# The first half batch of a gated scan, run in pieces of 128 tokens

### Which function is being tuned?

```python
# q, k, v, a_re, a_im: (4, 8, 768, 48)
mag = np.sqrt(a_re * a_re + a_im * a_im)
scale = np.minimum(mag, 0.999) / (mag + 1e-06)
a_re_n, a_im_n = (a_re * scale, a_im * scale)
for t in range(S):
    S_re, S_im = ar * S_re - ai * S_im + kv, ar * S_im + ai * S_re   # kv: outer product of k[t], v[t]
    y[:, :, t] = np.einsum('bhd,bhde->bhe', q[:, :, t], S_re)
# then, on x = y as (4, 768, 384):
theta = x @ w_theta; y = w_tok_r @ (x * cos(theta)) + w_tok_i @ (x * sin(theta)); u = x + y
x = u + relu(u @ w_ch)
out = (sigmoid(causal_conv5(x, conv_w)) * (x @ w_val)) @ w_out
```

### What does the change do?

For the first half batch, gates, angles, sums, sines and products are computed chunk by chunk (`piece(t, r, j)` is chunk j of the half where j is given). The products, six for each chunk, are spread over VectorE and GpSimd by `first_product`. Each engine's opening and its first slot become one list, `first`, in a new order, with the same work for the rest. Sines and cosines have semaphores of their own, the sums of the first half's logarithms use other banks, the first half's gates are loaded in six transfers, and the loads of q, k and v come in another order. ScalarE switches tables eleven times in `first`.

```diff
+        g_first = [sem(f"g_first{j}") for j in range(CP - 1)] + g_in[0:1]
...
-        sin_done = sem("sin_done")
+        sin_done, cos_done = sem("sin_done"), sem("cos_done")
         q_prod, k_prod = sem("q_prod"), sem("k_prod")
+        q_first = [sem(f"q_first{j}") for j in range(CP - 1)] + [q_prod]
+        k_first = [sem(f"k_first{j}") for j in range(CP - 1)] + [k_prod]
...
-        def phase1(before, slot):
-
-            before()
-            slot(0, 0, (0, 1), (1, 0))
+        def piece(t, r, j):
+
+            return part(t, r) if j is None else chunk(t, r * CP + j)
+
+        def steps_of(b, r, j=None):
+
+            return PARTS * b + r + CP if j is None else j + 1
+
+        def first_product(eng, ops, of_k, j, step):
+
+            t, done, decay = ((qq, q_first, ta), (kk, k_first, tb))[of_k]
+            if step == 0:
+                eng.wait_ge(q_in[0], 32)
+                eng.wait_ge(e_done, 2 * j + 1 + of_k)
+            else:
+                eng.wait_ge(done[j], step)
+                eng.wait_ge((sin_done, cos_done)[step - 1], j + 1)
+            hs = slice(j * H, (j + 1) * H)
+            ops.tensor_tensor(t[:, hs, 1 if step == 1 else 0, :], t[:, hs, 0, :], one((decay, re, im)[step], j),
+                              ALU.mult).then_inc(done[j], 1)
+
+        def phase1(first, slot):
+
+            first()
             slot(0, 1, (1, 0), (1, 1))
             yield
...
-            return (bG, bT[0], bT[1])[j] if is_first(b, r) else bG
+            return (bG, bY, bA[1])[j] if is_first(b, r) else bG
...
-                if c % CP == 0 and j % 2 == 0:
+                if not later(b) and c < CP and j % 2 == 0:
+                    pe.wait_ge((q_first, k_first)[j // 2][c], 3)
+                elif c % CP == 0 and j % 2 == 0:
                     pe.wait_ge((q_prod, k_prod)[j // 2], (PARTS * b + c // CP) * 3 + 3)
...
-            def before():
+            def first():
                 pe.wait_ge(const, 6)
                 cumulate_angles(0, 0, 0)
                 cumulate_angles(0, 0, 1)
-                for j in range(CP):
-                    cumulate_logs(0, 0, j)
+                cumulate_logs(0, 0, 0)
+                cumulate_logs(0, 0, 1)
                 cumulate_angles(0, 0, 2)
+                cumulate_logs(0, 0, 2)
+                transposes(0, 0, 0)
+                cumulate_angles(0, 1, 0)
+                transposes(0, 0, 1)
+                transposes(0, 0, 2)
+                state_step(0, 0)
                 chunk_decays(0, 0)
-                for j in range(4):
-                    transposes(0, 0, j)
+                cumulate_angles(0, 1, 1)
+                cumulate_logs(0, 1, 0)
+                scores(0, 0, 0)
+                transposes(0, 0, 3)
+                cumulate_angles(0, 1, 2)
+                transposes(0, 1, 0)
+                cumulate_logs(0, 1, 1)
+                transposes(0, 1, 1)
+                transposes(0, 1, 2)
+                scores(0, 0, 1)
+                cumulate_logs(0, 1, 2)
...
+                state_step(0, 2)
+                transposes(0, 3, 3)
+                outputs(0, 2, 0)
+                outputs(0, 2, 1)
...
+            def log_re(b, r, j=None):
+                act.wait_ge(g_in[r] if j is None else g_first[j], b * 32 + 32)
+                nc.scalar.activation(piece(ta, r, j), piece(re, r, j), ACT.Ln).then_inc(lr_done, 1)
+
+            def inverse_re(b, r, j=None):
+
+                act.wait_ge(lr_done, steps_of(b, r, j))
+                if j is None:
+                    act.wait_ge(rmin_done, PARTS * b + r + 1)
+                nc.scalar.activation(piece(re if j is None else tb, r, j), piece(ta, r, j), ACT.Exp,
+                                     scale=-1.0).then_inc(rd_done, 1)
...
+            def sine(b, r, j=None):
+                act.wait_ge(abs_done, steps_of(b, r, j))
+                if j is not None and j + 1 < CP:
+                    act.wait_ge(frac_done, j + 2)
+                elif r == 0:
                     act.wait_ge(carry_done, b + 1)
-                nc.scalar.activation(part(re, r), part(re, r), ACT.Sin, scale=-TURN).then_inc(sin_done, 1)
...
+                nc.scalar.activation(piece(re, r, j), piece(re, r, j), ACT.Sin, scale=-TURN).then_inc(sin_done, 1)
+
+            def cosine(b, r, j=None):
+                act.wait_ge(abs_done, steps_of(b, r, j))
+                nc.scalar.activation(piece(im, r, j), piece(im, r, j), ACT.Sin, scale=-TURN,
+                                     bias=bias[:, 0:1]).then_inc(cos_done, 1)
...
-            def before():
+            def first():
+
+                gate_tables()
                 act.wait_ge(const, 6)
-
+                log_re(0, 0, 0)
+                inverse_re(0, 0, 0)
+                log_re(0, 0, 1)
+                inverse_re(0, 0, 1)
+                log_re(0, 0, 2)
+                inverse_re(0, 0, 2)
+                log_tangent(0, 0, 0)
+                angle_tables()
+                angle(0, 0, 0)
+                angle(0, 0, 1)
                 gate_tables()
-                log_re(0, 0)
-                inverse_re(0, 0)
+                log_tangent(0, 0, 1)
+                log_tangent(0, 0, 2)
+                inverse_magnitude(0, 0, 0)
+                log_denominator(0, 0, 0)
+                inverse_magnitude(0, 0, 1)
+                inverse_magnitude(0, 0, 2)
+                log_denominator(0, 0, 1)
                 log_re(0, 1)
+                absolutes(0, 0, 0)
+                inverse_re(0, 1)
+                log_denominator(0, 0, 2)
+                decays(0, 0, 0)
+                decays(0, 0, 1)
                 angle_tables()
-                angle(0, 0)
-                gate_tables()
-                log_tangent(0, 0)
-                inverse_magnitude(0, 0)
-                log_denominator(0, 0)
-                inverse_re(0, 1)
-                for j in range(CP):
-                    decays(0, 0, j)
-                log_tangent(0, 1)
-                angle_tables()
-                absolutes(0, 0)
-                sine(0, 0)
-                cosine(0, 0)
-                for j in range(2):
-                    copy_q(0, 0, j)
-                copy_k(0, 0, 1)
+                angle(0, 0, 2)
+                sine(0, 0, 0)
+                absolutes(0, 0, 1)
+                cosine(0, 0, 0)
                 angle(0, 1)
                 gate_tables()
+                log_tangent(0, 1)
+                decays(0, 0, 2)
+                copy_q(0, 0, 0)
+                inverse_magnitude(0, 1)
+                absolutes(0, 0, 2)
+                log_denominator(0, 1)
+                angle_tables()
+                sine(0, 0, 1)
+                sine(0, 0, 2)
+                cosine(0, 0, 1)
+                copy_q(0, 0, 1)
+                cosine(0, 0, 2)
+                gate_tables()
+                decays(0, 1, 0)
+                copy_k(0, 0, 1)
+                copy_q(0, 1, 0)
+                decays(0, 1, 1)
+                absolutes(0, 1)
+                copy_q(0, 1, 1)
+                decays(0, 1, 2)
+                angle_tables()
+                sine(0, 1)
+                cosine(0, 1)
+                copy_k(0, 1, 1)
+                copy_x(0, 0)
+                copy_q(0, 2, 0)
+                copy_q(0, 2, 1)
+                gate_tables()
+                log_re(1, 0)
+                inverse_re(1, 0)
+                copy_k(0, 2, 1)
+                copy_q(0, 3, 0)
+                copy_x(0, 1)
+                copy_q(0, 3, 1)
+                angle_tables()
+                angle(1, 0)
+                gate_tables()
+                log_tangent(1, 0)
+                copy_k(0, 3, 1)
+                copy_x(0, 2)
...
+                if is_first(b, r):
+                    for loaded in g_first:
+                        dve.wait_ge(loaded, 32)
...
-            def before():
+            def first():
                 nc.vector.memset(dt48[:, :, :], 0.0)
                 nc.vector.memset(ones[:, :], 1.0)
                 nc.vector.memset(low[:, :], 1.0).then_inc(const, 1)
                 nc.vector.memset(lowest[:, 0:3:2], 1.0)
                 nc.vector.memset(lowest[:, 1:2], 0.0).then_inc(const, 1)
-                dve.wait_ge(const, 6)
-
+                tangent(0, 0, 0)
+                square(0, 0, 0)
+                tangent(0, 0, 1)
                 least_re(0, 0)
-                tangent(0, 0)
-                square(0, 0)
+                square(0, 0, 1)
+                tangent(0, 0, 2)
+                log_magnitude(0, 0, 0)
+                square(0, 0, 2)
+                fractions(0, 0, 0)
+                log_magnitude(0, 0, 1)
+                log_magnitude(0, 0, 2)
+                log_m(0, 0, 0)
                 least_re(0, 1)
-                fractions(0, 0, 0)
-                log_magnitude(0, 0)
+                log_m(0, 0, 1)
                 fractions(0, 0, 1)
-                log_m(0, 0)
                 tangent(0, 1)
+                log_m(0, 0, 2)
+                square(0, 1)
```

(183 more changed lines are left out.)

42 lines of the change are left out of this document (14 added, 28 removed).

### Where does the old version spend its time?

The page is one execution under the profiler, slowest core; times in us unless marked ns, Lnnn a source line. Parts: engine busy times, 40 slices in busy tenths (PEclk is TensorE's granted clock), DMA queues, the critical chain, the costliest instruction groups (busy, mean ns, idle before and its releaser), DMA issues.

```text
span 620.1 us, 10004 instructions
## 1 busy us (share of the span) xinstructions
PE 549.3 (89%) x3738; PEld 501.5 (81%) x3738; DVE 391.4 (63%) x573; ACT 342.9 (55%) x560; POOL 235.0 (38%) x197
## 2 busy tenths in 40 slices
PE   1629999999999998899999889998799997899984
PEld 0227878787788787789999789998799996899984
DVE  3557888888888766238705995129981179921491
ACT  6458787787877775544605584137661165811343
POOL 1323251606233243712526742136631165311531
PEclk9959999999999899759999999999999999899989
DMA  9510878380817363001002011020010020110002
GB/s 271 110 45 32 284 169 261 93 209 25 228 51 178 110 171 103 1 1 38 1 2 77 0 38 40 0 77 2 0 70 8 3 73 0 39 38 1 1 0 81
DMA packets 62617, 45.45 MB, mean 73 GB/s; under 512 B 51056, under 2 KB 57200, under 8 KB 62320
## 3 DMA queue, kind: packets, MB, share of 16 engines
q1 hardware_dynamic: 62576, 44.91, 25.5%
HBM read 35.40 MB, written 9.44 MB: 72 GB/s over the span
## 4 chain that ended last, share of the span: by engine, by line
PE 71%; DVE 13%; issue 7%; ACT 6%; DMA 1%; POOL 0%; DVEq 0%; POOLq 0%; SPq 0%; ACTq 0%
PE bank L478 12%; PE bank L479 12%; PE bank L480 12%; DVE gate L1226 7%; PE bank L293 7%; PE bank L305 7%; PE bank L333 5%; PE bank L315 4%; PE bank L338 3%; PE bank L366 3%; PE bank L354 3%; PE bank L369 2%; DVE gate L1234 1%; DVE x L1170 1%; DMA im<-a_im_dram 1%
## 5 line engine op out<-in xcount | busy, mean ns | idle before, releaser
L1335 POOL TENSOR_TENSOR kk<-kk,tb 128x384 f32<-128x384 f32 x24 | 29.3, 1219 | 143.4 <-ACT tb L652 143.1
L1207 DVE TENSOR_TENSOR x<-bank,xt 128x384 f32<-128x384 f32 x24 | 13.4, 558 | 106.0 <-PE bank L480 106.0
L1226 DVE SCALAR_TENSOR_TENSOR gate<-x,cw,gate 128x384 f32<-128x384 f32 x96 | 76.9, 864 | 0.0
L834 ACT ACTIVATE uh<-x 128x384 fp32r<-128x384 f32 x24 | 12.4, 524 | 110.8 <-DVE x L1207 104.3
L305 PE MATMUL bank<-qt,kt 96*128 96x128 f32 x384 | 56.5, 294 | 7.1 <-DVE kt L1020 4.2
L1372 POOL TENSOR_TENSOR ul<-x,uh 128x384 fp32r<-128x384 f32 x24 | 24.3, 1015 | 99.3 <-ACT uh L834 99.0
L305 PEld LDWEIGHTS bank<-qt,kt 96*128 96x128 f32 x384 | 49.9, 203 | 10.8 <-ACT qt L674 5.0
L1359 POOL TENSOR_TENSOR zsl<-x,zsh 128x384 fp32r<-128x384 f32 x24 | 28.3, 1192 | 59.1 <-ACT zsh L820 59.1
L478 PE MATMUL bank<-wtrh,zch 128*128 128x384 f32 x144 | 48.3, 335 | 0.8 <-DVE zcl L1182 0.5
L479 PE MATMUL bank<-wtil,zsh 128*128 128x384 f32 x144 | 48.1, 334 | 0.0
L480 PE MATMUL bank<-wtih,zsl 128*128 128x384 f32 x144 | 48.1, 334 | 0.0
(11 more groups left out here) (152 smaller groups left out, 1625.2 us busy)
## 6 DMA issues: line engine op xcount, KB each, us to landing
re<-a_re_dram SPq DMA_DIRECT2D x8, 576.0 KB, 3.8
im<-a_im_dram SPq DMA_DIRECT2D x8, 576.0 KB, 4.9
kk<-k_dram SPq DMA_DIRECT2D x8, 576.0 KB, 5.9
qq<-q_dram SPq DMA_DIRECT2D x8, 576.0 KB, 7.9
vv<-v_dram SPq DMA_DIRECT2D x8, 576.0 KB, 6.3
x_dram<-gate SPq DMA_DIRECT2D x16, 288.0 KB, 4.2
xt<-x_dram SPq DMA_DIRECT2D x4, 1152.0 KB, 5.3
out_dram<-gate SPq DMA_DIRECT2D x8, 576.0 KB, 3.0
```

The source lines that it names most:

```text
L1226: nc.vector.scalar_tensor_tensor(half(gatec, i), x2c[:, m, th * TH + n:th * TH + n + TH], cw[:, m, n:n + 1], half(gatec, i), ALU.mult, ALU ...
L1335: last = nc.gpsimd.tensor_tensor(kk[:, hs, 0, :], kk[:, hs, 0, :], one(tb, c), ALU.mult)
```

### How long did it take before?

| | us |
|---|---|
| median of 3 runs (lowest, highest) | 621.88 (620.54, 623.76) |
| the profiled execution's own time | 621.81 |
| its span | 620.1 |
| busy: TensorE, VectorE, ScalarE, GpSimd | 549.3, 391.4, 342.9, 235.0 |
| one copy of transposed queries on ScalarE (L674) | 0.587 |

### What was expected?

ScalarE was taken to bound the stretch up to the second slot: 57 us of work, started at about 3, plus some 6 of waits gives 66 instead of 75.2; about 9 saved, less perhaps 1: 621.9 - 8 = 614 us, between 608 and 621.

### Faster or slower?

The edit saved 2.5% of the run time.

| | before | after |
|---|---|---|
| median, us | 622.82 (4 runs, 620.54 to 626.09) | 605.46 (4 runs, 603.95 to 608.89) |
| ratio, 95% interval | | 0.9745 (0.9697 to 0.9792) |
| span of the profiled execution, us | 620.1 | 604.3 |
| first scores start, us | 45.73 | 34.56 |
| sixth and last group of scores of the first slot, us | 69.83 | 55.20 |

The account below looks back on a forecast made before the run.

Parts of the forecast that it names:

- What bounds the stretch: Opening: bound by a chain across engines; TensorE bounds from 48.3 us on, so whatever the opening saves should be kept.
- The first transposes: In the opening: waiting for 384 columns of products instead of 1,152, they start at about 24 us instead of 41.9.
- ScalarE's list, the mis-sized term: Up to the second slot: table loads 14.1, operations on 384 columns 19.1, on 1,152 15.1, copies 8.9; 57 us.
- The waits: Up to the second slot: ScalarE starts at about 3 us, then some 6 us waiting for VectorE and TensorE.
- ScalarE as the bound to the end of the stretch: Up to the second slot: ScalarE becomes the bound, so that slot starts at about 66 us instead of 75.2.
- Less perhaps 1 us for loads that meet: Later loads and weights now meet, taking perhaps 1 us off the about 9 us saved.
- The strongest way to the other side, half clock to the end of the slot: First slot: small TensorE pieces keep half clock, four more table loads; second slot at 78 us, 625 us; slower 0.08.

### Why was the prediction wrong?

It forecast 614 us, 8 us faster, within 608 to 621. The kernel took 605.5, 17.4 us faster. The direction and the place were right, the size was half. (A slot is the stretch with the scores, states and outputs of one half batch; the second begins with that half's first scores.) The second slot was put at 66 us and started at 60.45: that is 5.6 us of the 9.4 missed. Another 2.2 are what was taken off for loads that meet, which did not come, and the rest is the difference between medians and profiled executions.

- **What bounds the stretch.** It said that the opening is bound by a chain across engines, and that behind it TensorE bounds, so that what the opening saves is kept. From the second slot on this held: 14.6 us were saved by its start (75.01 to 60.45 us), 15.8 by the end of the span. In the first slot it does not hold by itself: with the new opening and that slot in its old order, 6.8 of 12.3 us were lost again before the second slot.
- **The first transposes.** It put them at 24 us instead of 41.9; they started at 26.8.
- **ScalarE's list, the mis-sized term.** It added up 57 us of ScalarE work up to the second slot, with 3 us ahead of it and 6 us of waits, to 66 us. The trace after shows 52.3 busy and 8.1 idle us: 60.4. The waits were sized well enough (9 against 8.1), the work 4.8 us too high. The sum took each record's length whole, but neighbours overlap: two exponentials of 0.47 us start at 19.27 and 19.64 us, 0.37 apart. The records ahead of 60.4 us add up to some 56.5 us and cover 52.3, so overlap is about 4.2 of the 4.8 us; two of the fifteen copies counted start only behind 60.4 us. "ScalarE: Activation LUTs" of the Trainium skill, section "What ACT_TABLE_LOAD costs", gives an overlap of about 93 ns for instructions back to back; here it is 100 ns.
- **ScalarE as the bound to the end of the stretch.** This step was wrong as well. Two more table loads, 2.6 us, put into ScalarE's list at 48 us moved nothing (second slot at 60.30 instead of 60.45 us). The same two at 26 us moved it by 4.6 us, to 65.01. ScalarE heads the chain only until 37.5 us; then GpSimd, VectorE and TensorE do. So with 52.3 us of work the prediction's sum would have come out at 61.3 us, near the measured 60.4, and part of that is luck: the list of ScalarE does not release the second slot.
- **Less perhaps 1 us for loads that meet.** No such loss shows: behind the start of the second slot the span is 1.2 us shorter, which is within the spread of executions.
- **The strongest way to the other side, half clock to the end of the slot.** It did not come: two products of the angles' sums take 1.62 us at 14.2 us and 1.65 at 22.8, but 0.85 at 27.6 us. TensorE was busy without a gap from 22.8 to 27.6 us at a granted clock of 0.50, and from 30 us on the clock is 1.00. But the danger is real. Where another order of the first slot left TensorE idle for 8.0 us, ten microseconds at a granted clock of 0.50 followed and the whole gain was gone (624.0 us, ratio to before 1.0006).

**The main cause of the measured gain has two halves, and the prediction saw one.** The opening in pieces of 128 tokens shortens the chain to the first scores: with it alone, and the first slot as before, the scores start at 33.4 instead of 45.7 us. (This opening also spreads the products over VectorE and GpSimd; how much of the 12.3 us is due to that was not tried.) But the second slot then starts at 69.5 instead of 75.0, and the kernel takes 616.5 us (ratio 0.9896). 6.8 of 12.3 us are given back: the old slot has ScalarE and VectorE wait in order for the gates of the half batch after next, which are loaded only after the first products (3.8 us on ScalarE), and TensorE falls to half clock behind that wait (granted clock 0.52). The new order is the other half: with it the second slot starts at 60.5 us and the kernel takes 605.5 us (0.9745). With all work on those gates moved to the end of the first slot, and no other weaving, the last of that slot's six groups of scores started at 56.3 us, 8.0 earlier than in the old order and 1.1 behind the whole change. That shows the mechanism up to there. In the rest of the slot that kernel loses 4.8 us on the whole change, where TensorE idles 2.2 us and then works for 5.7 us at half clock; that this comes from where the least value stands is read from the trace and was not tried. In time it cannot be told from the old order (ratios 0.9892 and 0.9896), so no run's time, but only the first slot of its trace, shows that the wait for those gates is what the new order removes.

What did little: loading the first gates in six pieces (0.8 us; with whole loads the second slot starts at 61.24), and the clock of the first transposes and scores by itself (1.3 us; the kernel before, with TensorE kept busy by needless products ahead of them, took 623.5 us, ratio 1.003, as these products also ran 2.05 us too long).

### What carries over to other kernels?

When a chain is shortened at its head, look through each engine's list for instructions that wait for something with a start of its own (a transfer into a buffer that has just come free): they did not show while the chain was late, and they take the gain back when it is early. Place such work behind all that the bounding engine needs, on every engine: a first try that moved it only part of the way made TensorE wait for 8.0 us at another place. And look at the granted clock behind an added idle gap of TensorE: here 2.6 us of delay on ScalarE, with a gap of 2.2 us on TensorE, cost 4.6 us.

### What did the runs show of the hardware?

An elementwise product on VectorE and one on GpSimd, each with both inputs in SBUF, do not run side by side. In the kernel before:

```profile
36.84 1.36 DVE L1002 TENSOR_TENSOR qq<-qq,re 128x1152 f32<-128x1152 f32 x1 [4.56 <-ACT re L663]
36.88 3.79 POOL L1353 TENSOR_TENSOR kk<-kk,re 128x1152 f32<-128x1152 f32 x1 [6.77 <-ACT re L663]
38.23 3.65 DVE L1008 TENSOR_TENSOR qq<-qq,im 128x1152 f32<-128x1152 f32 x1
```

and in the kernel after:

```profile
44.66 2.63 POOL L1520 TENSOR_TENSOR kk<-kk,re 128x1152 f32<-128x1152 f32 x1
44.71 3.79 DVE L1127 TENSOR_TENSOR qq<-qq,re 128x1152 f32<-128x1152 f32 x1 [0.81 <-POOL qq L1512]
```

The product that takes VectorE 1.36 us alone ends 1.2 us behind GpSimd's end in both, whatever its record says (40.67 and 41.88; 47.29 and 48.50 us); GpSimd's takes 2.63 us when it starts first and 3.79 when VectorE does. "SBUF — State Buffer" of the Trainium skill, section "SBUF: two separate sides", states that the two engines share a pair of ports as a lock, which the first to start holds for its whole instruction; the traces agree. In the kernel before it cost 2.3 us on the way to the first transposes (3.65 instead of 1.36 us). In the one after it stands behind them and holds up the state's decay (48.43 us), for which TensorE idles 0.9 us. That part of the gain is read from the traces and was not tried by itself.

A switch of tables costs 1.28 us and little more: in the kernel after with the needless early pair, loads start at 25.14, 26.42 and 27.71 us, and the next operation at 29.01.
